# Moving the loads of the experts' first weights in SyncE's queue

## The chip, the cores and the metric

One core of a Trainium2 chip runs the kernel. The metric is the device time of one execution in microseconds (us), the median of several runs. A profiled execution gives the trace from which the rows below are taken; its own time stands beside the median in the table further down.

## The reference

Three layers follow each other, all in fp32.

```
# 1. chunked attention: batch 4, heads 8, seq 768, head_dim 64; chunk 32, left 16, right 8, 8 memory keys
scores = scale * q_c @ concat(mem_k, k_ctx).T ; a = softmax(scores) ; out = a @ concat(mem_v, v_ctx)
x = out.transpose(0, 2, 1, 3).reshape(3072, 512)
# 2. soft mixture of experts: 8 experts, 4 slots each, hidden width 1024
logits = x @ phi ; d = softmax over tokens ; slot_input = d.T @ x
slot_out[e] = relu(slot_input[e] @ w1[e]) @ w2[e]
x = softmax over slots(logits) @ slot_out
# 3. last layer: d_ff 2048
y = (s * relu(x @ w_in)**2 + b) @ w_out
```

## The kernel before

**Attention.** The 32 heads are worked off as 16 units of two heads. A unit's queries and window keys come in one transfer of 876 KB (`load_qk`, line 219), its window values in one of 780 KB (`load_values`, line 225). Both tiles, `qkT` and `v_win`, have two buffers (NQ = NV = 2). TensorE (PE) takes the units in a loop over pairs (lines 747 to 805). In unit n it first transposes the probabilities of this unit in two halves of three matmuls (line 673); between the halves it waits for the keys of unit n+1 (lines 751 and 779). It then makes the scores of unit n+1 (line 664), transposes x of the unit before (line 695), does a part of the router that differs with n modulo 4 (lines 704, 715, 725, 740), and ends with the products with the values of unit n (line 681), which count `attn_made` up. VectorE and ScalarE do the softmax beside that.

**The experts.** After unit 15 the router is finished and the experts' slots are multiplied with w1 (`up`, line 835), then with w2 (`down`, line 859); the last layer follows (lines 889 to 907) and takes over half of the time. w1 lies in HBM as 16 pieces of 1024 KB; four pieces are one quarter of w1, and the ring's four slots hold the four quarters. All loads of w1 (`load_up`, line 229) go to places that nothing else uses before, so they wait for nothing.

**SyncE's queue.** All loads are issued by SyncE (SP) in one order, written out by hand, and move through one hardware queue in that order. In the loop over n (lines 239 to 245) the turn of unit n issues: the keys of unit n+2, which wait for the scores of unit n; one piece of w1 (from n = 4 on); the values of unit n+2, which wait until the products with the values of unit n are done (`attn_made`). SP does one thing at a time, so a load behind such a wait is issued only after it: the keys of unit n+3 follow right behind the values of unit n+2, and both go out when PE ends unit n. After the loop the last four pieces of w1 go out, then w2, w_in and w_out, with waits for buffers that PE has to free.

Of the kernel before, what the change touches and what calls it, by code (L numbers as in the profile page):

```python
# [17 lines left out]
def build(nc, qk, v, phi, w1, w2, w_in, w_out, s_in, b_in, out):  # L18
    UNITS = qk.shape[0]
# [142 lines left out]
    with ctx:  # L162
# [50 lines left out]
        @block.sync  # L213
        def _(sp):
            def load_qk(n):

                if n >= NQ:
                    sp.wait_ge(scores_made, 2 * (n - NQ) + 2)
                sp.dma_start(qkT[:, n % NQ], qk[n]).then_inc(qk_loaded[n % NQ], 16)

            def load_values(n):

                if n >= NV:
                    sp.wait_ge(attn_made, 2 * (n - NV) + 2)
                sp.dma_start(v_win[:, n % NV], v[n]).then_inc(v_loaded[n % NV], 16)

            def load_up(i):

                sp.dma_start(ring[:, i // 4, i % 4 * 2048:(i % 4 + 1) * 2048], w1[i // 4, i % 4]
                             ).then_inc(w1_loaded[i // 4], 16)  # L230

            load_qk(0)
            load_values(0)
            load_qk(1)
            sp.dma_start(phi1[:], phi.rearrange("(f p) s -> p f s", p=P)).then_inc(phi_loaded, 16)
            load_values(1)
            sp.dma_start(s_col[:], s_in.unsqueeze(0).to_broadcast([P, 1])).then_inc(const_loaded, 16)
            sp.dma_start(b_col[:], b_in.unsqueeze(0).to_broadcast([P, 1])).then_inc(const_loaded, 16)
            for n in range(UNITS):
                if n + NQ < UNITS:  # L240
                    load_qk(n + NQ)
                if n >= 4:
                    load_up(n - 4)
                if n + NV < UNITS:
                    load_values(n + NV)
            for n in range(UNITS - 4, UNITS):
                load_up(n)

            sp.wait_ge(scores_made, 2 * UNITS)
            for i in range(EXP):  # L250
                if i == 1:

                    sp.wait_ge(attn_made, 2 * UNITS)
                if i >= 3:
                    sp.wait_ge(hid_made, (i - 3) // 2 + 1)
                sp.dma_start(w2_at[i], w2[i]).then_inc(w2_loaded[i], 16)
            for f in range(FK):
                if f == 2:
                    sp.wait_ge(hid_made, EXP // 2)
                sp.dma_start(w_in_at[:, f * F2:(f + 1) * F2], w_in[f * P:(f + 1) * P]).then_inc(wi_loaded[f], 16)  # L260
            for i in range(4):
                sp.wait_ge(eout_made, (2, 2, 3, 3)[i])
                sp.dma_start(ring[:, W_OUT, i * 2048:(i + 1) * 2048], w_out[i]).then_inc(wo_loaded[i], 16)

            with sp.Fori(0, NB) as n:
                for t in range(TT):
                    sp.wait_ge(y_ready, n * TT + (t + 1 + TT))
                    sp.dma_start(out_t[n, t], y_out[:, t]).then_inc(y_stored[t], 16)
            for t in range(TT):
                sp.wait_ge(y_stored[t], 16 * (NB + 1))  # L270
# [729 lines left out]
```

## Time and profile before

| what | value |
|---|---|
| median of 3 runs | 495.86 us (494.95 to 498.11) |
| profiled execution, its own time | 498.44 us |
| its span in the trace | 496.3 us |
| TensorE busy (matmul) | 433.6 us, 87% of the span |
| VectorE / ScalarE / GpSimd busy | 53% / 38% / 5% |
| moved by DMA | 75.71 MB, mean 153 GB/s over the span |

The time outside the span is 2.1 us (498.44 - 496.3). The profiled execution is 2.6 us above the median of the runs. Times in rows are us from the span's start.

### The profile page before, as it was taken

To read this page: it belongs to the slowest core of one execution; us is meant where nothing else is said; L and a number is where in the kernel's file an instruction comes from. 1 tells how busy PE (TensorE), PEld (TensorE's weight loads), DVE (VectorE), ACT (ScalarE), POOL (GpSimd) and SP (SyncE) were. 2 spreads that over 40 slices of the span, in tenths; PEclk is the share of its full clock that TensorE was granted. 3 is DMA by queue.
4 is the path that set the end of the run, shared out by engine and by line. 5 is a ranking of instruction groups with operands and counts; after the bars stand their busy time and mean duration, and the time that the engine had idled before them with its cause. 6 is when DMAs were issued, how large, how long until landed. Compare 5 with 4: busy or idle time off the path is not lost.

```text
span 496.3 us, 12222 instructions
## 1 busy us (share of the span) xinstructions
PE 433.6 (87%) x5093; PEld 322.3 (65%) x5093; DVE 262.4 (53%) x484; ACT 188.5 (38%) x350; POOL 24.5 (5%) x29
## 2 busy tenths in 40 slices
PE   2658878878689884689999999999999999999997
PEld 2445556655333231478788888888888888888885
DVE  2436857768422005996664446444644464455443
ACT  2224444434301015645533444333444333444330
POOL 2000000000000006910000000000000000000000
PEclk9779998989759998899999999999999999999999
DMA  7548999999989997000020002000200020011002
GB/s 295 196 140 322 370 382 358 381 397 406 432 382 379 429 414 303 0 1 1 2 85 1 0 0 85 0 0 0 85 0 0 0 85 0 0 37 49 1 1 85
DMA packets 13508, 75.71 MB, mean 153 GB/s; under 512 B 2224, under 2 KB 2224, under 8 KB 9392
## 3 DMA queue, kind: packets, MB, share of 16 engines
q1 hardware_dynamic: 13488, 75.44, 38.3%
q8 instruction: 13, 0.21, 0.2%
q14 instruction: 7, 0.06, 0.0%
HBM read 69.14 MB, written 6.29 MB: 152 GB/s over the span
## 4 chain that ended last, share of the span: by engine, by line
PE 81%; DVE 6%; issue 5%; DMA 4%; ACT 3%; SPq 0%; DVEq 0%; ACTq 0%
PE bank L905 17%; PE bank L906 17%; PE bank L907 17%; DMA qkT<-in_qk 4%; PE bank L896 4%; PE bank L664 4%; PE bank L835 3%; PE bank L681 3%; PE bank L859 3%; PE bank L695 3%; PE bank L673 3%; PE bank L725 2%; PE bank L704 2%; DVE wo_lo L624 1%; DVE sqr L615 1%
## 5 line engine op out<-in xcount | busy, mean ns | idle before, releaser
L905 PE MATMUL bank<-wo_hi,g_hi 128*128 128x512 f32 x384 | 151.9, 396 | 9.2 <-DVE g_lo L619 5.8
L906 PE MATMUL bank<-wo_lo,g_hi 128*128 128x512 f32 x384 | 151.2, 394 | 0.0
L907 PE MATMUL bank<-wo_hi,g_lo 128*128 128x512 f32 x384 | 150.1, 391 | 0.0
L615 DVE TENSOR_TENSOR sqr<-relu 128x512 f32<-128x512 f32 x96 | 69.6, 725 | 111.4 <-ACT relu L398 111.4
L398 ACT ACTIVATE relu<-bank 128x512 f32<-128x512 f32 x96 | 57.4, 598 | 160.5 <-PE bank L896 152.6
L905 PEld LDWEIGHTS bank<-wo_hi,g_hi 128*128 128x128 f32 x384 | 72.6, 189 | 27.1 <-issue 10.9
L906 PEld LDWEIGHTS bank<-wo_lo,g_hi 128*128 128x128 f32 x384 | 72.7, 189 | 16.1 <-issue 0.2
L907 PEld LDWEIGHTS bank<-wo_hi,g_lo 128*128 128x128 f32 x384 | 72.6, 189 | 15.9
L619 DVE TENSOR_TENSOR g_lo<-sqr,g_hi 128x512 fp32r<-128x512 f32 x96 | 69.3, 722 | 3.9
L401 ACT ACTIVATE g_hi<-relu 128x512 fp32r<-128x512 f32 x96 | 60.8, 634 | 3.1
L896 PE MATMUL bank<-comb,wh 128*128 (+1 forms) x96 | 38.2, 400 | 2.9 <-DVE wh L597 2.5
L423 DVE TENSOR_REDUCE smax<-bank 128x6 f32<-128x384 f32 x32 | 17.6, 551 | 27.3 <-PE bank L664 27.3
L310 ACT ACTIVATE probT<-bank 128x384 f32<-128x384 f32 x32 | 14.6, 489 | 40.0 <-PE bank L673 39.8
L317 ACT ACTIVATE prob<-prob 128x384 f32<-128x384 f32 x32 | 16.6, 522 | 27.7 <-DVE prob L425 27.6
L673 PE MATMUL bank<-ident,prob 128*128 128x128 f32 x96 | 16.9, 308 | 11.5 <-issue 5.2
L664 PE MATMUL bank<-qkT 64*32 64x64 f32 x1536 | 21.1, 253 | 5.5 <-DMA qkT<-in_qk 5.5
L681 PE MATMUL bank<-v_win,probT 64*32 64x65 f32 x1536 | 20.4, 240 | 5.7 <-issue 5.7
L695 PE MATMUL bank<-ident,x 128*128 128x128 f32 x96 | 16.6, 318 | 9.0 <-issue 7.1
L673 PEld LDWEIGHTS bank<-ident,prob 128*128 128x128 f32 x96 | 11.2, 153 | 20.1 <-issue 17.2
L664 PEld LDWEIGHTS bank<-qkT 64*32 64x32 f32 x1536 | 18.1, 118 | 8.5 <-DMA qkT<-in_qk 5.5
L681 PEld LDWEIGHTS bank<-v_win,probT 64*32 64x32 f32 x1536 | 17.6, 112 | 9.0 <-issue 8.7
L631 DVE SCALAR_TENSOR_TENSOR y_out<-bank,s_col,bias 128x512 f32<-128x512 f32 x24 | 16.7, 750 | 12.2 <-PE bank L907 12.2
(102 smaller groups left out, 303.1 us busy)
## 6 DMA issues: line engine op xcount, KB each, us to landing
ring<-in_w SPq DMA_DIRECT2D x16, 1024.0 KB, 10.9
qkT<-in_qk SPq DMA_DIRECT2D x16, 876.0 KB, 8.4
v_win<-in_v SPq DMA_DIRECT2D x16, 780.0 KB, 6.7
ring<-in_w SPq DMA_DIRECT2D x5, 2048.0 KB, 12.8
w_first<-in_w SPq DMA_DIRECT2D x3, 2048.0 KB, 22.2
out<-y_out SPq DMA_DIRECT2D x24, 256.0 KB, 2.1
ring<-in_w_in SPq DMA_DIRECT2D x4, 1024.0 KB, 21.7
ring<-in_w_out SPq DMA_DIRECT2D x4, 1024.0 KB, 16.4
```

Source lines behind the costliest of these rows:

```text
L398: nc.scalar.activation(relu[:, f % 2], bank[4 + f % 2][:], ACT.Relu).then_inc(relu_ready, 1)
L401: nc.scalar.activation(g_hi[:, f % 4], relu[:, f % 2], ACT.Square).then_inc(hi_ready, 1)
L615: nc.vector.tensor_tensor(sqr[:, f % 2], relu[:, f % 2], relu[:, f % 2], ALU.mult).then_inc(sqr_ready, 1)
L619: nc.vector.tensor_tensor(g_lo[:, f % 4], sqr[:, f % 2], g_hi[:, f % 4].bitcast(F32), ALU.subtract).then_inc(lo_ready, 1)
L664: last = nc.tensor.matmul(bank[SB[a]][g * CHUNK:(g + 1) * CHUNK, t * WIN:(t + 1) * WIN], query(u, a, c * CHUNK, CHUNK), keys(u, a, c), sta ...
L673: last = nc.tensor.transpose(bank[TB[h]][:, t * P:(t + 1) * P], prob[:, HALF * h + t], ident[:])
L681: last = nc.tensor.matmul(bank[OB[a]][g * CHUNK:(g + 1) * CHUNK, t * VC:(t + 1) * VC], probT[a * WIN:(a + 1) * WIN, t, g * CHUNK:(g + 1) * ...
L695: last = nc.tensor.transpose(bank[TB[h]][:, t * P:(t + 1) * P], x[:, at, HALF * h + t], ident[:])
L896: nc.tensor.matmul(bank[4 + f % 2][:], wh[:, f * P:(f + 1) * P], comb[:, bass.ds(blk * BLK, BLK)], start=True, stop=True).then_inc(h_made, 1)
L905: nc.tensor.matmul(bank[t][:], g_hi[:, f % 4, cols], wo_hi[:, f], start=(f == 0), stop=False)
L906: nc.tensor.matmul(bank[t][:], g_hi[:, f % 4, cols], wo_lo[:, f], start=False, stop=False)
L907: last = nc.tensor.matmul(bank[t][:], g_lo[:, f % 4, cols], wo_hi[:, f], start=False, stop=(f == KF - 1))
```

## The change

The loop that issues the loads places the pieces of w1 differently. Before, pieces 0 to 11 went out one by one behind the keys in the turns n = 4 to 15. After, pieces 0 to 7 go out in pairs in the turns n = 0 to 3, pieces 8, 9, 10 and 11 in the turns n = 5, 7, 9 and 11. The last four pieces follow after the loop, as before. Nothing else differs: the same transfers with the same sizes, the same waits.

```diff
             for n in range(UNITS):
                 if n + NQ < UNITS:
                     load_qk(n + NQ)
-                if n >= 4:
-                    load_up(n - 4)
+                if n < 4:
+                    load_up(2 * n)
+                    load_up(2 * n + 1)
+                elif n % 2 == 1 and n < UNITS - 4:
+                    load_up(8 + (n - 5) // 2)
                 if n + NV < UNITS:
                     load_values(n + NV)
             for n in range(UNITS - 4, UNITS):
                 load_up(n)
```

## Rows read from the trace of the kernel before

**Rows 1.** The page: what DMA moved in 40 slices of 12.4 us.
```profile
GB/s 295 196 140 322 370 382 358 381 397 406 432 382 379 429 414 303 0 1 1 2 85 1 0 0 85 0 0 0 85 0 0 0 85 0 0 37 49 1 1 85
```

**Rows 2.** The chain that ended last, in order of time: start, length, what.
```profile
142.68 6.08 PE bank L835 x32
```

**Rows 3.** Timeline of SyncE's issues: L225 is released by the end of a unit.
```profile
18.51 0.33 SPq L225 DMA_DIRECT2D v_win<-in_v  x1
...
27.23 0.33 SPq L225 DMA_DIRECT2D v_win<-in_v  x1
...
36.70 0.33 SPq L225 DMA_DIRECT2D v_win<-in_v  x1
...
42.63 0.33 SPq L225 DMA_DIRECT2D v_win<-in_v  x1
...
49.06 0.33 SPq L225 DMA_DIRECT2D v_win<-in_v  x1
...
63.45 0.33 SPq L225 DMA_DIRECT2D v_win<-in_v  x1
...
69.30 0.33 SPq L225 DMA_DIRECT2D v_win<-in_v  x1
...
78.54 0.33 SPq L225 DMA_DIRECT2D v_win<-in_v  x1
...
99.18 0.33 SPq L225 DMA_DIRECT2D v_win<-in_v  x1
...
107.40 0.33 SPq L225 DMA_DIRECT2D v_win<-in_v  x1
```

**Rows 4.** Timeline of PE: matmuls, in brackets the idle time before them and its releaser.
```profile
17.10 1.38 PE L681 MATMUL bank<-v_win,probT 64*32 64x65 f32 x96 [3.21 <-issue]
...
26.00 1.20 PE L681 MATMUL bank<-v_win,probT 64*32 64x65 f32 x96 [1.90 <-issue]
...
30.47 0.87 PE L673 MATMUL bank<-ident,prob 128*128 128x128 f32 x6 [2.57 <-issue]
...
43.91 0.87 PE L673 MATMUL bank<-ident,prob 128*128 128x128 f32 x6 [0.50 <-issue]
...
72.55 0.90 PE L673 MATMUL bank<-ident,prob 128*128 128x128 f32 x3 [1.25 <-DMA qkT<-in_qk]
```

**Rows 5.** Timeline of PE's weight loads: the second half of unit 5's transposes.
```profile
50.36 0.31 PEld L673 LDWEIGHTS bank<-ident,prob 128*128 128x128 f32 x3 [0.27 <-issue]
```

**Rows 6.** Windows of 3 us: busy time of each engine, PE's granted clock, DMA share, GB/s.
```profile
72.00:75.00 3.00, 2.45 (x99) 1.88 (x99) 0.28 (x1) 0.49 (x1) 0.00 (x0) 0.57 1.00 411
```

**Rows 7.** The page, DMA issues: count, KB each, median us from issue to landing.
```profile
ring<-in_w SPq DMA_DIRECT2D x16, 1024.0 KB, 10.9
qkT<-in_qk SPq DMA_DIRECT2D x16, 876.0 KB, 8.4
v_win<-in_v SPq DMA_DIRECT2D x16, 780.0 KB, 6.7
```

**Rows 8.** Line L229 between 114 and 118 us: six pieces of w1 in a row.
```profile
L229 SPq DMA_DIRECT2D ring<-in_w x6: 431/435/591, 114.2 to 116.7; - x6
...
DMA to landing us min/median/max: 8.9/13.9/18.9
```

**Rows 9.** Line L219 between 7 and 7.5 us: unit 2's keys, issued at 7.19.
```profile
DMA to landing us min/median/max: 8.0/8.0/8.0
```

**Rows 10.** What DMA moved between 60 and 80 us, and between 80 and 100 us.
```profile
DMA packets 1209, 7.71 MB, mean 386 GB/s; under 512 B 138, under 2 KB 138, under 8 KB 833
DMA packets 1171, 7.36 MB, mean 368 GB/s; under 512 B 129, under 2 KB 129, under 8 KB 877
```

**Rows 11.** Loads of code, 23.5 to 24 us and 27 to 27.5 us: packets, MB, share of 16 engines.
```profile
q8 instruction: 1, 0.02, 11.6%
q8 instruction: 1, 0.02, 11.5%
```

**Rows 12.** Line L225 between 36.6 and 36.8 us: unit 4's values, issued at 36.70.
```profile
DMA to landing us min/median/max: 4.3/4.3/4.3
```

## The prediction

> **What bounds the kernel now.** I began with the chain that ended last. Up to 142.68 us it is the attention on PE and the router behind it, then the first product with w1 [rows 2], and after that nothing that waits for the loads moved here. So the question is when PE ends its units. Inside the loop the chain leaves PE for a transfer in two places only, both a load of keys. Next I read SyncE's timeline, because each load of values there is issued when PE ends a unit; the distance of two such rows is the length of a unit [rows 3]. Unit 4 takes 49.06 - 42.63 = 6.43 us, unit 8, which has the same work, 78.54 - 69.30 = 9.24, and unit 12, again the same work, 107.40 - 99.18 = 8.22. The PE timeline says why: the second half of unit 8's transposes waits 1.25 us for the next unit's keys [rows 4]; unit 12 has the other long wait of this kind. After that wait PE runs at a granted clock of 0.57, near the lower of its two levels (1.2 of 2.4 GHz) [rows 6], which is the rest of the loss.
>
> Why are the keys late? From 60 to 100 us DMA moves 368 to 386 GB/s without a pause [rows 10]. One unit's keys, values and piece of w1 are 876 + 780 + 1024 KB = 2.74 MB [rows 7], that is 7.1 us at 386 GB/s, while a pair such as units 4 and 7 needs only 6.43 and 5.85 us (69.30 - 63.45) [rows 3] of PE. The queue is behind, so keys wait in it. In the first 50 us DMA moves only 295, 196, 140 and 322 GB/s [rows 1]: there is room, and the change fills it.
>
> **What the change removes.** With a piece of w1 in every second turn only, four units carry 4 x 1.70 + 2 x 1.05 = 8.9 MB, 23.0 us at 386 GB/s; PE needs about 26.7 us for four units (units 4 to 7, 69.30 - 42.63). The queue is then no longer behind in the later units, and the waits of units 8 and 12 go: 9.24 - 6.43 = 2.81 and 8.22 - 6.43 = 1.79 us, and some 0.3 in unit 13, which has a small wait of the same kind. Removed: **4.9 us**. That is all there is to win in this stretch.
>
> **What the change adds.** Eight pieces, 8.39 MB, go between the keys and values of the first units. I follow the queue. Unit 2's keys are issued at 7.19 and land 8.0 us later, at 15.2 [rows 9]. Six pieces in a row landed 8.9 us after 114.2 at first and 18.9 us after 116.7 at last, at 123.1 and 135.6: 2.5 us a piece, 419 GB/s [rows 8]. Pieces 0 and 1 are so done at 15.2 + 5.0 = 20.2 us, about when unit 2's values, issued at 18.51 [rows 3], would start anyway: these two cost nothing.
>
> From 20.2 on the queue is never empty: per turn 0.80 + 0.90 + 2.10 = 3.79 MB, 9.8 us at 386 GB/s, so pieces 2 and 3 are done at 30.0 and pieces 4 and 5 at 39.8, while the next values are issued at 27.23 and 36.70 and the ones after at 42.63 [rows 3]. The keys that matter:
> - Unit 5's keys: from 20.2 on three loads of values, three of keys, four pieces = 9.28 MB. They land at 44.2 (at 419 GB/s 42.3, at 368 GB/s 45.4). Needed in unit 4 at the middle of its transposes, 43.91 + 0.43 = 44.3 [rows 4]. Wait: 0, at most 1.1.
> - Unit 6's keys: four loads of values, four of keys, six pieces = 13.07 MB. They land at 54.1 (51.4 to 55.7). Needed in unit 5 at 50.36 [rows 5]. Wait: **3.7 us** (1.0 to 5.3). A wait in unit 4 would not add to this one, as the landing is fixed by the queue.
>
> I take 386 GB/s because that is the same mix under the same load, and not 419, which pieces of w1 reach alone. A wait of that length also lowers the clock as in unit 8, where after 1.25 us of waiting 9.24 - 6.43 - 1.25 = 1.56 us were lost; unit 12 lost 1.79 with wait and clock together. I take **1.0** (0.5 to 1.6). If unit 4 waits too it pays the clock by itself: 0 to 1.6, taken as **0.3**.
>
> The Trainium skill has a lower rate: its page DMA: Bandwidth & Descriptors (Specifications) gives about 358 GB/s as the limit of HBM for one core. The trace does not agree, with 386 GB/s over 20 us [rows 10]. By the page's figure unit 6's keys would land at 56.7, an estimate from that page, the wait would be 6.3 us, and the sum 2.6 us above the one below; the third rival is this outcome, priced by rows.
>
> **Later units.** In the turns that keep a piece (n = 7 and n = 11) the queue is a little behind for one unit. From the end of unit 6 (63.45 in the rows) 2.74 MB are moved; counting the time from issue until the bytes flow (a load of values issued with an almost empty queue, at 36.70, landed 4.3 us later [rows 12]; 0.80 MB take 1.9 us at 419 GB/s, which leaves 2.4), they are done 2.4 + 7.1 = 9.5 us after it. The next values and keys take 4.4 us, to 13.9. They are needed in unit 9, 5.85 + 6.43 + 1.3 = 13.6 after the same point (1.3 is 50.36 - 49.06 in unit 5, [rows 3, 5]). So unit 9 and unit 13 wait 0 to 0.9 each: together **1.0** taken.
>
> **Costs taken as nothing.** SyncE's issues take 0.43 us each; two more in a turn lie before a wait of several us for the end of a unit. The last pieces of w1 land at 135.6 now [rows 8], before `up` starts at 142.68 [rows 2], and will land earlier, since only four follow the loop instead of six in a row; the later loads of w2 wait for PE, not for the queue. If w_out came a little earlier from the emptier queue, GpSimd's sum over it would begin up to 0.5 us earlier; I count 0.
>
> **The sum.** -4.9 + 3.7 + 1.0 + 0.3 + 1.0 = +1.1 us. Against the profiled execution that is 498.44 + 1.1 = 499.5; against the median of the runs 495.86 + 1.1 = **497.0 us**. The wait moves from units 8 and 12 to unit 5; its sum stays.
>
> **The rivals.**
> - *The full gain.* The queue reaches 419 GB/s in the early stretch, because pieces of w1 are half of its bytes there: unit 6's keys at 51.4, wait 1.0, clock 0.5, nothing later: -4.9 + 1.5 = -3.4, 492.5 us; with no wait at all -4.9, 491.0. For it: six pieces are 6.3 of the 13.07 MB, and pieces alone do move at that rate [rows 8]. Against it: 368 to 386 GB/s held over 40 us [rows 10].
> - *PE's code comes late (slower).* In the first pass PE stands still 3.21, 1.90 and 2.57 us for nothing that the trace shows but loads of code beside it [rows 4, 11]. Now these stand beside a full queue. If each wait doubles, +7.7 us before unit 5. It decides from 4.7 us on, where PE arrives at unit 5's transposes later than its keys and the wait there is gone; then the sum is -4.9 + 7.7 + 1.0 = +3.8, 499.7 us. Against it: the code packet at 23.5 us, with the queue busy, took 11.6% of its window, the one at 27.0, with the queue empty, 11.5% [rows 11], and the wait at the busy place was the shorter one (1.90 against 2.57).
> - *The queue is slower than its mean (slower).* A load that finds the queue almost empty starts badly (4.3 us for 1.9 us of bytes) [rows 12], and the early turns are issued with only some 3 us left in the queue. If they go at the lower 368 GB/s [rows 10], everything is at its upper end: wait in unit 5 5.3, clock 1.6, unit 4 pays 1.6, the later units 1.8: -4.9 + 10.3 = +5.4, 501.3 us. It makes the kernel slower as soon as the rate is below 386.
> - *The change does not do what it says.* Keys were late for another reason than w1: unit 2's keys, with no w1 in the queue, took 8.0 us [rows 9], hardly less than the median of all, 8.4 [rows 7]. Then units 8 and 12 keep their waits and unit 5's is added: +5, 500.9 us.
>
> **How the numbers follow.** The forecast has 0.57, the full gain 0.16, late code 0.09, the slow queue 0.13, no effect 0.05. The bounds of the forecast's own terms: wait in unit 5 from 1.8 (398 GB/s) to 4.4 (378), clocks 0.5 to 2.4, later waits 0 to 1.8, that is -2.6 to +3.7, 493.3 to 499.6. The range reaches to the full gain below and past late code above: 492.2 to 501.2 leaves out some 0.15. A measurement of this kernel can tell about 1%, 5 us. Faster by more needs -5.0, which is more than all that is removed: 0.05. Slower by more than 5 us is most of the slow queue, half of no effect and the ends of the others: 0.15. The rest is 0.80.
>
> **What would show it.** In the profile after: SyncE's values at the end of units 8 and 12 come 6.4 us after those before (right) or over 8 (the waits stayed). PE's second half of transposes in unit 5 has an idle time of 2 to 5 us put down to qkT, with a clock near 0.5 behind it. DMA in slices 2 to 4 rises to 380 GB/s. PE's waits at 17, 26 and 30 us keep their length; if they grow by over 1 us each, late code is at work. If unit 5 waits under 1.5 us I am wrong in the rate; if units 8 and 12 still wait, in the cause.

## The result and the profile after

Over six executions each, the change takes 502.52 us in the median (501.22 to 503.70) and the kernel before 495.4 us (493.76 to 501.30; three of its six are those of the table ahead). The two medians are 7.1 us apart. The ratio on record of the two kernels' times is 1.0106, with a 95% interval of 1.0074 to 1.0138, and the text goes by it: **slower by 1.1%, about 5.2 us**. The profiled execution after takes 501.41 us, its span is 499.2 us; against the profile before (498.44 and 496.3) that is 3.0 and 2.9 us more, so the two traces show a bit over half of the 5.2 us. Where the other half is, a second trace of both kernels shows further down.

I read the trace after in the same order as that of before. First the page's line of what DMA moved, which answers to [rows 1]: the room in the second and third slice is filled, 363 and 360 GB/s instead of 196 and 140, and the later slices are emptier.

```profile
GB/s 288 363 360 376 398 224 356 284 360 342 431 255 305 432 417 362 0 0 2 2 85 0 1 0 84 0 0 0 84 0 0 0 84 0 0 28 58 0 2 84
```

Then SyncE's timeline, which answers to [rows 3]: each issue of line 225 is the end of a unit. The rows are the ends of units 0 to 5, 7, 8, 11, 12 and 13.

```profile
19.45 0.33 SPq L225 DMA_DIRECT2D v_win<-in_v  x1
...
29.35 0.33 SPq L225 DMA_DIRECT2D v_win<-in_v  x1
...
40.54 0.33 SPq L225 DMA_DIRECT2D v_win<-in_v  x1
...
46.12 0.33 SPq L225 DMA_DIRECT2D v_win<-in_v  x1
...
52.64 0.33 SPq L225 DMA_DIRECT2D v_win<-in_v  x1
...
62.62 0.33 SPq L225 DMA_DIRECT2D v_win<-in_v  x1
...
76.70 0.33 SPq L225 DMA_DIRECT2D v_win<-in_v  x1
...
83.31 0.33 SPq L225 DMA_DIRECT2D v_win<-in_v  x1
...
103.99 0.33 SPq L225 DMA_DIRECT2D v_win<-in_v  x1
...
110.56 0.33 SPq L225 DMA_DIRECT2D v_win<-in_v  x1
...
116.79 0.33 SPq L225 DMA_DIRECT2D v_win<-in_v  x1
```

Units 8 and 12 take 6.61 and 6.57 us now, instead of 9.24 and 8.22: their waits are gone, 4.3 us. But unit 5 takes 62.62 - 52.64 = 9.98 us; it took 55.22 - 49.06 = 6.16 (55.22 is the row of before between two of [rows 3]). And unit 2 ends at 40.54 instead of 36.70, so 3.84 us were lost before any unit waited for keys. Unit 13 ends at 116.79; in before this row is

```profile
113.84 0.33 SPq L225 DMA_DIRECT2D v_win<-in_v  x1
```

and the difference of 2.95 us is that of the spans: what is won or lost after the units cancels in these two traces.

The PE timeline after shows both losses; the rows answer to [rows 4]. The last one is the second half of unit 5's transposes.

```profile
17.79 1.63 PE L684 MATMUL bank<-v_win,probT 64*32 64x65 f32 x96 [4.08 <-issue]
...
22.00 0.87 PE L676 MATMUL bank<-ident,prob 128*128 128x128 f32 x3 [1.22 <-issue]
...
27.68 1.63 PE L684 MATMUL bank<-v_win,probT 64*32 64x65 f32 x96 [1.78 <-issue]
...
33.52 1.54 PE L676 MATMUL bank<-ident,prob 128*128 128x128 f32 x6 [3.14 <-issue]
...
57.22 0.52 PE L676 MATMUL bank<-ident,prob 128*128 128x128 f32 x3 [3.28 <-DMA qkT<-in_qk]
```

Unit 5 waits 3.28 us for unit 6's keys, as forecast (3.7), and the clock is at 0.72 in the window behind it:

```profile
57.00:60.00 3.00, 2.76 (x104) 2.39 (x105) 0.88 (x2) 1.39 (x5) 0.00 (x0) 0.72 1.01 421
```

The waits that end with "issue" are those in which PE waits for nothing that the trace shows; loads of code stand beside them [rows 11]. They were 3.21, 1.90 and 2.57 us and are 4.08, 1.78 and 3.14, with 1.22 in a place that had 0.48.

### The profile page after: what moved, and what is told of

Same layout as the page of the kernel before. It is cut to its first block, busy times and chain, and to the rows that moved or that the text cites. A ratio compares the mean times of both kernels' runs of the same rounds, so it can differ in the third digit from the quotient of the medians.

```text
span 499.2 us, 12222 instructions
## 1 busy us (share of the span) xinstructions
PE 432.9 (87%) x5093; PEld 322.4 (65%) x5093; DVE 262.5 (53%) x484; ACT 188.5 (38%) x350; POOL 24.5 (5%) x29
## 4 chain that ended last, share of the span: by engine, by line
PE 82%; issue 6%; DVE 6%; DMA 3%; ACT 2%; SPq 0%; DVEq 0%; ACTq 0%
PE bank L908 17%; PE bank L909 17%; PE bank L910 17%; PE bank L899 4%; PE bank L667 4%; PE bank L684 4%; PE bank L838 3%; DMA qkT<-in_qk 3%; PE bank L676 3%; PE bank L862 3%; PE bank L698 3%; PE bank L728 2%; PE bank L707 2%; DVE wo_lo L627 1%; DVE sqr L618 1%
## 5 line engine op out<-in xcount | busy, mean ns | idle before, releaser
L684 PE MATMUL bank<-v_win,probT 64*32 64x65 f32 x1536 | 20.7, 244 | 7.5 <-issue 7.5
L676 PEld LDWEIGHTS bank<-ident,prob 128*128 128x128 f32 x96 | 11.5, 155 | 21.9 <-issue 21.8
L667 PE MATMUL bank<-qkT 64*32 64x64 f32 x1536 | 20.7, 248 | 5.4 <-DMA qkT<-in_qk 5.4
## 6 DMA issues: line engine op xcount, KB each, us to landing
ring<-in_w_out SPq DMA_DIRECT2D x4, 1024.0 KB, 16.4
```

Of the source, the lines that this page charges most:

```text
L667: last = nc.tensor.matmul(bank[SB[a]][g * CHUNK:(g + 1) * CHUNK, t * WIN:(t + 1) * WIN], query(u, a, c * CHUNK, CHUNK), keys(u, a, c), sta ...
L676: last = nc.tensor.transpose(bank[TB[h]][:, t * P:(t + 1) * P], prob[:, HALF * h + t], ident[:])
L684: last = nc.tensor.matmul(bank[OB[a]][g * CHUNK:(g + 1) * CHUNK, t * VC:(t + 1) * VC], probT[a * WIN:(a + 1) * WIN, t, g * CHUNK:(g + 1) * ...
```

## The experiments

Each kernel moves pieces of w1 only, if nothing else is said. The edit, shown against the kernel before, replaces its two lines by a table from turn to pieces, and the loop after it starts at the first piece left:

```diff
+            W1_TURN = {2: (0,), 3: (1,), 4: (2,), ...}
...
-                if n >= 4:
-                    load_up(n - 4)
+                for i in W1_TURN.get(n, ()):
+                    load_up(i)
...
-            for n in range(UNITS - 4, UNITS):
+            for n in range(10, UNITS):
```

Theory 1 was formed from the trace after: the change costs in two places, PE's first pass of code and unit 5's wait, and wins back the waits of units 8 and 12. Its rivals stand with each run. All ratios are to the kernel before in the same session.

**Only the late half.** `{5: (0,), 7: (1,), 9: (2,), 11: (3,)}`, twelve after the loop.

> No pieces in turns 0 to 3; one each in turns 5, 7, 9, 11; the other twelve after the loop. Theory 1 (the pairs cost in two places: PE's first pass of code, +3.8 us by the end of unit 2, and unit 5's wait for keys, +3.8; units 8 and 12 give back 4.3): unit 2 ends at 36.7 +- 0.5 and unit 5 at 55.2 as before, unit 13 about 4.5 earlier than before, at 109.3. But twelve pieces then stand ahead of w2, 12.6 MB, 30 us: the first three pieces of w2 land some 7 us later than before (150.3) and the last product with w2 waits; total 495 to 500, the gain eaten at the end. Rival (the first pass varies by itself, whatever is queued): unit 2 ends anywhere from 36.7 to 40.5.

Measured: ratio 1.0163 (1.0111 to 1.0216). Unit 2 ends at 36.82 and unit 13 at 109.39, 4.45 us before that of before, both as theory 1 has it. But the total is 8 us worse, more than I expected: the whole gain and 8 us more are lost behind the units. Which row shows that comes under the drain, below.

**Without the pair of turn 3.** `{0: (0, 1), 1: (2, 3), 2: (4, 5), 5: (6,), 7: (7,), 9: (8,), 11: (9,)}`

> As after, without the pair of turn 3: six pieces in turns 0 to 2, one each in turns 5, 7, 9, 11, six after the loop. Theory 1: unit 2 ends at 40.5 as in after, the wait of unit 5 (3.28 us) is gone because 2.1 MB fewer stand ahead of unit 6's keys, unit 13 ends at 113, 0.5 to 1 before that of before; total 495 +- 1.5. Rival (the queue is simply slow in the early stretch): the wait in unit 5 stays over 1.5 us and the total is above 498.

Measured: ratio 1.0037 (1.0008 to 1.0065). No unit waits for keys; unit 5 takes 57.39 - 51.12 = 6.27 us:

```profile
51.12 0.33 SPq L225 DMA_DIRECT2D v_win<-in_v  x1
...
57.39 0.33 SPq L225 DMA_DIRECT2D v_win<-in_v  x1
```

So the wait of unit 5 is the queue's backlog, and taking out 2.1 MB removes it. The total stays above before, and I had expected it at or under before (495). Its trace does not show where that is lost: units 1 and 2 take 22.27 us, but unit 0 ended early (16.83) and unit 13 at 111.61, before that of before, and the profiled execution, 495.54 us, is the fastest of ten (median 499.34). That the first pass costs more than what is left of the gain is argued.

**Only the pair of turn 0.** `{0: (0, 1), 6: (2,), 7: (3,), ..., 15: (11,)}`

> Pieces 0 and 1 in turn 0, none in turns 1 to 5, then one each in turns 6 to 15 as before, four after the loop. I forecast these two pieces to cost nothing, as the queue stood empty there. Theory 1: PE's first wait for code is 4.1 us instead of 3.2 and unit 0 ends at 19.4 instead of 18.5, unit 1 some 0.5 later still; from unit 2 on no more is lost, unit 8 and 12 keep their waits of 2.8 and 1.8 us, perhaps less in unit 8; total 496.5 to 497.5. Rival (the first pass varies by itself): unit 0 ends at 18.5 and the total is that of before, 495.4.

Measured: ratio 1.0013 (0.9976 to 1.0050), no difference that can be told. Unit 0 ends at 19.51, as theory 1 has it, but other kernels with nothing in that place end it at 19.47 and 19.65 too, so that number decides nothing. Units 1 and 2 together take 18.41 us, as in before, so in this trace the pair of turn 0 costs little there. It moves a wait all the same: the second half of unit 1's transposes waits 2.71 us, against 0.48 in before, and the wait before the values of unit 1, 1.90 in before, shrinks to 0.15. The total alone decides less, because units 8 and 12 did not keep their waits, as I had expected, but take 6.61 and 7.17 us.

**Every fourth turn left out.** `{4: (0,), 5: (1,), 7: (2,), 8: (3,), 9: (4,), 11: (5,), 12: (6,), 13: (7,), 15: (8,)}`

> Nothing in turns 0 to 3; one piece in every turn from 4 to 15 except 6, 10 and 14, so nine in the loop and seven after it. Theory 1: the first pass is as before (unit 2 at 36.7); unit 9's keys, behind no piece of turn 6, land at 70 instead of 72.5 and unit 8 does not wait, nor unit 12; unit 13 ends 4 to 4.5 earlier than before, seven pieces ahead of w2 cost nothing; total 491 to 492. Rival (the queue, still carrying 25 us of loads in 26.7 us of units, only moves the waits to other units): total 494 to 496.

Measured: ratio 0.9993 (0.9961 to 1.0025). The waits of units 8 and 12 are gone (6.57 and 6.61 us) and unit 13 ends at 108.67, 5.2 us before that of before, yet the total does not move. Neither theory named the place: no other unit waits, the gain is given back later.

**The drain.** Two rows show where. The first is SyncE's issue of the loads of w2 that wait for the first product with w1, the second is GpSimd's sum over w_out, which starts when the first quarter of w_out has landed. Before:

```profile
148.78 10.21 SPq L256 DMA_DIRECT2D ring<-in_w  x5
```
```profile
189.52 1.27 POOL L299 TENSOR_TENSOR colsum<-ring 128x512 f32<-128x512 f32 x1 [185.10 <-DMA ring<-in_w_out]
```

After:

```profile
151.74 10.22 SPq L259 DMA_DIRECT2D ring<-in_w  x5
```
```profile
192.43 1.27 POOL L302 TENSOR_TENSOR colsum<-ring 128x512 f32<-128x512 f32 x1 [188.02 <-DMA ring<-in_w_out]
```

Every fourth turn left out, with PE's own wait for w_in, which before does not have:

```profile
143.67 10.22 SPq L257 DMA_DIRECT2D ring<-in_w  x5
```
```profile
188.43 1.26 POOL L300 TENSOR_TENSOR colsum<-ring 128x512 f32<-128x512 f32 x1 [184.00 <-DMA ring<-in_w_out]
```
```profile
185.90 1.06 PE L890 MATMUL bank<-ring,eoutT 128*32 128x512 f32 x8 [1.41 <-DMA ring<-in_w_in]
```

Only the late half:

```profile
142.48 10.22 SPq L257 DMA_DIRECT2D ring<-in_w  x5
```
```profile
196.53 1.26 POOL L300 TENSOR_TENSOR colsum<-ring 128x512 f32<-128x512 f32 x1 [192.10 <-DMA ring<-in_w_out]
```

From one row to the other: 40.7 us in before (six pieces behind the last values, those of turns 14 and 15 counted), 40.7 in after (four), 44.8 with eight, 54.1 with twelve. With up to six the queue runs empty about when PE asks for the rest of w2 (before moves 131 GB/s from 148 to 150 us, and after none from 146 to 148). With eight it still moves the first loads of w2, since the last piece of w1 landed at 112.8 + 22.4 = 135.2; with twelve it still moves w1, to 117.4 + 27.6 = 145.0. What is won in the units counts only as far as the queue has less left to move by as much.

**Single pieces in ten turns.** `{2: (0,), 3: (1,), 4: (2,), 5: (3,), 7: (4,), 8: (5,), 9: (6,), 11: (7,), 12: (8,), 13: (9,)}`, twice.

> One piece in each of the turns 2, 3, 4, 5, 7, 8, 9, 11, 12, 13, six after the last values: as in before, but without turns 6 and 10, whose pieces stand ahead of the keys that units 8 and 12 wait for. Theory 1 with the drain (from the end of the first product with w1 the loads of w2, w_in and w_out run 40.7 us to GpSimd's sum, if nothing older is in the queue, and GpSimd's end sets the end): first pass 36.5 to 37.5, no wait for keys in units 5, 8 and 12, unit 13 ends at 109.5 to 110.5, the queue is empty when the first product with w1 ends, GpSimd starts 40.7 us behind it, total 3.5 to 4.5 us under before. Rival (the gain is always eaten at the end, as in the kernel that skipped every fourth turn): GpSimd starts 43 us or more behind and the total is within 1 us of before.

> The kernel with single pieces in turns 2, 3, 4, 5, 7, 8, 9, 11, 12, 13 once more, to narrow its interval (0.9932 to 1.0001 at first). Theory 1: units 1 and 2 18 to 19 us, waits of units 5, 8 and 12 gone, unit 13 ends 2 to 5 before that of before; ratio 0.992 to 0.997. Rival (no net gain): ratio 0.998 to 1.002.

Measured: ratios 0.9966 (0.9932 to 1.0001) and 0.9956 (0.9926 to 0.9985), some 2 us **faster than before** and 7 us than the change. Units 8 and 12 do not wait, six pieces drain in 41.15 and 40.63 us. Units 1 and 2 take 18.96 and 18.40 us. Not all came as expected: in the second trace unit 5 still waits 1.27 us, unit 13 ends 0.85 to 1.95 us before that of before instead of 2 to 5, and the gain is half of the 3.5 to 4.5 us of the first expectation.

**One piece in turn 3.** `{0: (0, 1), 1: (2, 3), 2: (4, 5), 3: (6,), 5: (7,), 7: (8,), 9: (9,), 11: (10,)}`

> As after, with one piece in turn 3 instead of two; eleven pieces before the last values, five after. Theory 1 (unit 5's wait is the queue's backlog): one piece is 2.5 us of queue, so the wait of 3.28 us falls to 0 to 1.0; first pass as in after, 39 to 40.5; unit 13 ends between the kernel without the pair (111.6) and after (116.8), at 112 to 113.5; total 1.5 to 3 us under after. Rival (the wait in unit 5 comes from what PE and the queue do at that moment, whatever stands there): wait over 2 us.

Measured: ratio 1.0066 (1.0025 to 1.0107). Unit 5 waits 0.78 us, unit 4 0.31:

```profile
56.51 0.52 PE L674 MATMUL bank<-ident,prob 128*128 128x128 f32 x3 [0.78 <-DMA qkT<-in_qk]
```

3.28 us with two pieces, 0.78 with one, none with none: 2.5 us for the second piece, the 2.5 us of [rows 8]. Unit 2 ends at 41.61 and unit 13 at 115.54, later than the 39 to 40.5 and 112 to 113.5 that I expected; unit 0 had ended at 20.52.

**The same change with short rows.** Pieces 0 to 7 as four transfers each:

```diff
-                sp.dma_start(ring[:, i // 4, i % 4 * 2048:(i % 4 + 1) * 2048], w1[i // 4, i % 4]
-                             ).then_inc(w1_loaded[i // 4], 16)
+                parts = 4 if i < 8 else 1
+                w = 2048 // parts
+                for p in range(parts):
+                    sp.dma_start(ring[:, i // 4, i % 4 * 2048 + p * w:i % 4 * 2048 + (p + 1) * w],
+                                 w1[i // 4, i % 4][:, p * w:(p + 1) * w]).then_inc(w1_loaded[i // 4], 16)
...
-                pe.wait_ge(w1_loaded[i], 64)
+                pe.wait_ge(w1_loaded[i], 256 if i < 2 else 64)
```

> The change as it is, but pieces 0 to 7 are each four transfers with rows of 2 KB instead of one with rows of 8 KB; bytes and turns as in after. Theory 1a (a load of PE's code waits behind the packets of w1 that stand at its DMA engine, so short packets shorten it): PE's waits without a releaser in the first 34 us sum to about 9 us instead of 10.7 (8.5 in before), unit 2 ends at 37.5 to 38.5. Theory 1b (the code shares the engines' rate with whatever is queued, packet length does not matter): sum 10 to 11, unit 2 at 39.5 to 40.5. In both the wait of unit 5 stays or grows, as the queue is no faster with short rows.

Measured: ratio 1.0130 (1.0054 to 1.0205). PE's waits without a releaser that end in the first 34 us are 4.22, 0.46, 2.29 and 3.38, together 10.35 us, but a fifth one ends just behind that mark:

```profile
35.67 1.54 PE L679 MATMUL bank<-ident,prob 128*128 128x128 f32 x6 [2.26 <-issue]
```

The five are 12.61 us, more than either theory had, and the same five after are 4.08 + 0.47 + 1.22 + 1.78 + 3.14 = 10.69. Unit 2 ends at 42.68 and unit 5 waits 3.14 us. Short rows do not help, and the run gives theory 1a nothing. But the queue also moved less, 307 GB/s over units 1 and 2 instead of 355 after, so what the length of the rows does by itself stays open. That a DMA engine takes turns between its queues packet by packet is what the Trainium skill says (DMA: Bandwidth & Descriptors, Queues, rings and completion order). If shorter rows make shorter packets, PE's waits for code should have shrunk by that rule alone; this run shows the contrary, 12.61 us instead of 10.69.

**Pairs in turns 1 and 2.** `{1: (0, 1), 2: (2, 3), 7: (4,), 8: (5,), 9: (6,), 11: (7,), 12: (8,), 13: (9,)}`: ten and six pieces as with single pieces, and no wait for keys.

> Pieces 0 to 3 in pairs in the turns 1 and 2, then one each in turns 7, 8, 9, 11, 12, 13, six after the last values: the same ten before and six after as the kernel with single pieces in turns 2 to 5, and none that units 5, 8 or 12 wait behind. Theory 1 (pairs that stand in the queue while PE loads its code for units 1 and 2 delay that code): units 1 and 2 together take 21 to 22.5 us instead of 18 to 19, unit 13 ends 2.5 to 3.5 later than with single pieces, total 2 to 3.5 us above that kernel and near before. Rival (the length of units 1 and 2 differs from run to run, not by the pairs): 18 to 19 us, total as with single pieces.

Measured: ratio 1.0010 (0.9980 to 1.0041), 2.7 us above the second measurement of the single pieces (0.9956); the two intervals touch. Units 1 and 2 take 37.34 - 16.42 = 20.92 us:

```profile
16.42 0.33 SPq L225 DMA_DIRECT2D v_win<-in_v  x1
...
37.34 0.33 SPq L225 DMA_DIRECT2D v_win<-in_v  x1
```

With single pieces, second trace, 37.26 - 18.86 = 18.40:

```profile
18.86 0.33 SPq L225 DMA_DIRECT2D v_win<-in_v  x1
...
37.26 0.33 SPq L225 DMA_DIRECT2D v_win<-in_v  x1
```

The view of waits says by what, over units 1 and 2 of each (in total, times, longest). Pairs in turns 1 and 2:

```profile
PE bank L674 <- issue: 3.7, 2, 3.0
PE bank L682 <- issue: 2.4, 1, 2.4
```

Single pieces:

```profile
PE bank L674 <- issue: 2.1, 3, 1.2
PE bank L682 <- issue: 1.8, 1, 1.8
```

PE's waits without a releaser are 2.2 us longer. Unit 13, which I expected later, ended earlier (109.72 against 112.05). The two executions are level when unit 2 ends, 37.34 and 37.26: unit 0 ended 2.4 us earlier with the pairs, with nothing of w1 in the queue in either, and units 1 and 2 gave that back. The 2.3 us come after that, from units 3 and 5, which take 5.45 and 6.35 us here and 6.24 and 7.95 with single pieces, where unit 5 waits for keys.

The traces also say when code was loaded. In both executions PE waits before unit 2's transposes, 3.0 us with the pairs and 1.2 with single pieces. The values of unit 1, ahead of that wait, start at

```profile
24.66 1.64 PE L682 MATMUL bank<-v_win,probT 64*32 64x65 f32 x96 [2.44 <-issue]
```
```profile
26.30 1.63 PE L682 MATMUL bank<-v_win,probT 64*32 64x65 f32 x96 [1.82 <-issue]
```

with pairs and with single pieces, and the next packet of code moves between 27.0 and 27.5 us in both, 2.3 us later in the one and 0.7 in the other:

```profile
q8 instruction: 1, 0.02, 12.2%
```
```profile
q8 instruction: 1, 0.02, 11.5%
```

In all thirteen traces unit 2's transposes start 3.2 to 3.6 us after that packet. It moves 0.7 to 1.2 us after the values of unit 1 start in the seven traces without pairs in turns 1 and 2, and 1.6 to 3.0 us after in the six with them.

**A second trace of before and after**, both unchanged.

> The kernel before, unchanged, for a second look at what differs from execution to execution. Theory 1: units 1 and 2 together 18 to 19 us (18.2 in the first look), units 8 and 12 wait and take over 8 us; unit 0 may end anywhere from 16.8 to 19.5, with one more or one fewer load of code. Rival (the first pass varies by itself): units 1 and 2 over 20 us.

> The change, unchanged, for a second look. Theory 1: units 1 and 2 together 21 to 22.5 us (21.1 in the first look), unit 5 waits 2.5 to 4 us for its keys, units 8 and 12 take 6.6. Rival (the first pass varies by itself): units 1 and 2 under 19.5 us.

Measured: 496.84 and 503.72 us. In before, units 1 and 2 take 19.30 us, and unit 8 only 7.34, unit 12 6.61:

```profile
71.23 0.33 SPq L225 DMA_DIRECT2D v_win<-in_v  x1
...
78.57 0.33 SPq L225 DMA_DIRECT2D v_win<-in_v  x1
...
99.91 0.33 SPq L225 DMA_DIRECT2D v_win<-in_v  x1
...
106.52 0.33 SPq L225 DMA_DIRECT2D v_win<-in_v  x1
```

So the waits that the change removes, 4.3 us in the execution that I read, are 0.8 in this one (7.34 + 6.61 less the 13.18 of units 8 and 12 after): my expectation of over 8 us was wrong. In after, units 1 and 2 take 20.93 us, and units 4 and 5 both wait:

```profile
50.82 0.55 PE L676 MATMUL bank<-ident,prob 128*128 128x128 f32 x3 [1.49 <-DMA qkT<-in_qk]
...
60.14 0.88 PE L676 MATMUL bank<-ident,prob 128*128 128x128 f32 x3 [3.22 <-DMA qkT<-in_qk]
```

All traces side by side (us, differences of SyncE's rows):

| kernel | unit 0 ends | units 1+2 | unit 5 | unit 8 | unit 12 | unit 13 ends |
|---|---|---|---|---|---|---|
| before, two traces | 18.51, 19.65 | 18.19, 19.30 | 6.16, 6.18 | 9.24, 7.34 | 8.22, 6.61 | 113.84, 112.90 |
| after, two traces | 19.45, 20.72 | 21.09, 20.93 | 9.98, 10.00 | 6.61, 6.61 | 6.57, 6.59 | 116.79, 119.88 |
| only the late half | 18.78 | 18.04 | 6.27 | 6.61 | 6.58 | 109.39 |
| only the pair of turn 0 | 19.51 | 18.41 | 6.40 | 6.61 | 7.17 | 111.98 |
| every fourth left out | 16.85 | 18.81 | 6.17 | 6.57 | 6.61 | 108.67 |
| single pieces, two traces | 19.47, 18.86 | 18.96, 18.40 | 6.47, 7.95 | 6.61, 6.61 | 6.58, 6.59 | 111.89, 112.05 |
| without the pair of turn 3 | 16.83 | 22.27 | 6.27 | 6.61 | 6.58 | 111.61 |
| one piece in turn 3 | 20.52 | 21.09 | 6.88 | 6.61 | 6.59 | 115.54 |
| short rows | 19.82 | 22.86 | 10.70 | 6.57 | 6.61 | 121.43 |
| pairs in turns 1 and 2 | 16.42 | 20.92 | 6.35 | 6.58 | 6.57 | 109.72 |

Units 1 and 2 take 18.0 to 19.3 us in the seven traces without pairs in turns 1 and 2, and 20.9 to 22.9 in the six with them. The rival that the first pass varies by itself falls for these two units, and holds for unit 0, which ends between 16.4 and 20.7 us whatever is queued.

Not all of the longer time is waiting. Units 1 and 2 in before and after, first trace each:

```profile
18.51:36.70 18.19, 12.02 (x414) 9.14 (x414) 7.74 (x20) 5.45 (x12) 0.00 (x0) 0.69 0.53 189
```
```profile
19.45:40.54 21.09, 13.68 (x414) 10.17 (x414) 7.75 (x20) 5.55 (x12) 0.00 (x0) 0.50 0.93 355
```

The same 414 matmuls are busy 12.02 us in the one, at a mean granted clock of 0.69, and 13.68 in the other, at 0.50; the waits without a releaser are 6.1 and 7.4 us. So of 2.9 us 1.3 are waits and 1.7 are slower matmuls. The single pieces decide between the two: there the matmuls take 13.68 and 13.67 us, as after, and the waits 5.3 and 4.7 us, so against them the difference is waiting alone. (The rows of these two give the granted clock as 1.00, which their matmul times, those of 0.50 after, do not bear out.) Over all traces the means are 5.8 us of waits without pairs and 8.0 with, and 12.8 and 13.5 us of matmuls.

## Why the prediction was right in kind and short in size

The forecast was +1.1 us, the measurement +5.2 by the ratio; slower by over 1% had a chance of 0.15. On the 495.86 us from which the forecast started, +5.2 is 501.1, just inside the range (492.2 to 501.2); the median itself, 502.52, lies 1.3 us past it. Both lie past the bounds of the forecast's own terms (493.3 to 499.6); the range reaches that far only because it went past the rival of late code, whose term stood at 0 in the sum.

**The step that failed: "What the change adds".** Its list of costs ended with unit 5 and the later units, and the early pairs came in as bytes alone. The first pairs in the queue also lengthen units 1 and 2. I had this as the second rival, with a chance of 0.09 and so with 0 in the sum. The means of the table are 18.6 us without (seven traces) and 21.5 with (six): **2.9 us** that the sum lacked, some 2.1 of them waits without a releaser and 0.7 slower matmuls; in the two traces of after against the two of before the whole is 2.3. Runs show that the pairs of turns 1 and 2 do it. That the waits are waits for code rests on times: the packet of code before unit 2's transposes moves later beside the pairs, and PE goes on 3.2 to 3.6 us after it in every trace. Why the packet moves later stays open, and no run took the code away. My row against it compared how long a packet of code takes, 11.6% and 11.5% [rows 11], and not how late it moves. That could be read: in before the values of unit 1 start at 26.00 [rows 4] and the packet moves between 27.0 and 27.5 [rows 11]; after, they start at 27.68 and it moves between 30.0 and 30.5:

```profile
q8 instruction: 1, 0.02, 12.2%
```

From one wait of 1.90 us beside a full queue I concluded too much. The rival's rule that a wait in the first pass would take the wait of unit 5 away did not hold either: the queue was late by as much.

**The wait of unit 5** was right: 3.7 us and 1.0 for the clock forecast, 3.28 us of waiting and 3.82 in all measured, 3.82 again between the second traces. Where the wait sits, that it is the queue's backlog, and 2.5 us a piece, all held. Unit 6's keys were issued at 46.49 and landed 10.4 us later, at 56.9, not at 54.1. The second piece of turn 0 landed at 21.3, so the 13.07 MB after it went at 13.07 / 35.6 = 367 GB/s, just below my lower bound (368) rather than at 386. PE came 3.6 us later too (57.22 - 3.28 = 53.94 against 50.36), which hid the error: that the wait came out near the forecast is luck. The landing row for these keys, and for the two pieces of turn 0:

```profile
DMA to landing us min/median/max: 10.4/10.4/10.4
```
```profile
DMA to landing us min/median/max: 11.5/12.4/13.4
```

The 358 GB/s of the Trainium skill's page DMA: Bandwidth & Descriptors (Specifications) is nearer to this 367 than my 386 was, but not a limit here: the window behind the wait shows 421 GB/s.

**The wait of unit 4**, taken as 0.3 us of clock with a bound of 1.6, is nothing in the first trace and 1.7 us in the second (55.65 - 47.52 = 8.13 us for the unit, against 6.43).

**The later waits**, +1.0 us, did not come: units 9 and 13 take 6.17 and 6.23 us.

**What is removed**, -4.9 us, measured -4.3 in the first pair of traces. But one execution of before had shown a large case: in the second trace units 8 and 12 have only 0.8 us over their floor of 6.6. Over both traces the mean is 8.29 + 7.42 - 13.19 = 2.5 us. The term should have had a range, 0.8 to 4.9.

**The sum again**, with two traces of each kernel: unit 0 +1.0 (19.08 to 20.09, which may be chance), units 1 and 2 +2.3, unit 4 +0.9, unit 5 +3.8, units 8 and 12 -2.5, all else -0.5: **+5.0 us** at the end of unit 13 (113.37 to 118.34), beside +5.2 us by the ratio. The rivals of the full gain and of no effect fell; the slow queue was half right, in its rate and not in its price.

## What to carry to other kernels

A queue that stands empty early in a trace is not free room: look at what the engines wait for there without a releaser, and price a full queue beside it, because a load of code is a transfer too. Where a wait in one execution is the whole gain, look at a second execution before it goes into a sum. And when loads are spread differently, count what is left in the queue at the point where the next stage starts: here ten pieces had to be moved before the last values, or what the units won was lost in the drain.

## What I had not expected of the hardware

- Six transfers of 1 MB more behind the last values lengthen the drain by 13.4 us (40.7 to 54.1), and two more by 4.1, while up to six cost nothing there.
- Pairs in the queue lengthen PE's waits for nothing visible by about 2.2 us over two units, and a packet of code moves 1.6 to 3.0 us after PE went on instead of 0.7 to 1.2. Rows of 2 KB instead of 8 KB did not shorten the waits; with short rows units 4 and 5 took 8.21 and 10.70 us, longer than with long ones in the first trace.
- Unit 0 ends anywhere between 16.4 and 20.7 us; the three traces below 17 us (16.42, 16.83, 16.85) have a first wait of 1.4 us without a releaser, the others one of 3.2 to 5.3 us. In the three the first packet of code moves at 9.9 to 10.1 us, in the others at 14.4 to 16.3, 2.7 us before PE goes on. What decides between the two stays open; the pair of turn 0 does not, since one of the three has it.
